# Start of a linear-attention and feed-forward kernel: products in TensorE's waits, state steps moved between engines, job 2 a slot later

## The diff under test

Both attention jobs ahead of the first block are touched, and job 2.

- `warm_up` products, whose results nobody reads, are made at five more places of TensorE's list.
- The first state step of jobs 0 and 1, a copy, is made on ScalarE (`see_first`); their last step is made later on VectorE (`end_first_states`), behind both masks and the first low result. TensorE waits for both of those steps before the first low picks, which write into the banks that they read.
- The decays of job 0 come in two transfers, one issued by SyncE, one by ScalarE.
- Job 2 is at slot 4, not 3. Its scan, inversions and chained decays stand elsewhere in VectorE's list, and so do the first two `make_low`.
- The fourth weight cast stands behind the casts of the picked rows.

```diff
-EARLY_SLOTS = (3, 8, 12, 16, 20, 24, 30, 34, 37, 40)
+EARLY_SLOTS = (4, 8, 12, 16, 20, 24, 30, 34, 37, 40)
...
+        def decay_count(d):
+            return load_count(d, 1) + (16 if d % NB == 0 else 0)
+
+        def first_decays(u):
+            to = decay_of(0).rearrange("p (u c) -> p u c", u=2)
+            return to[:, u, 0:2 * 2 * SEG], qkd[0, u, :, 2 * HTOK:2 * HTOK + 2 * 2 * SEG]
...
         def steps_after(d):
-            return sum((6, 6, 5)[place(e)[1]] for e in range(d + 1))
+            if d < FIRST_JOBS:
+                return 4 * (d + 1)
+            return sum((6, 6, 5)[place(e)[1]] for e in range(d + 1)) - FIRST_JOBS
...
                 for hf, c0, n, at in parts:
+                    if d == 0:
+                        sp.dma_start(*first_decays(0)).then_inc(decay_loaded[nb], 16)
+                        continue
...
+            def see_first(d):
+                act.wait_ge(updates_ready, d + 1)
+                act.wait_ge(masks_ready, MASKS_MADE)
+                nc.scalar.copy(state_in[:, d % 2, 1, :, 0, 0:DH], updates_of(d, 0)[:, :, 0]).then_inc(first_seen, 1)
...
+            nc.scalar.dma_start(*first_decays(1)).then_inc(decay_loaded[0], 16)
             make_picks()
             copy_turned(0)
             cast_weights(0, 0)
+            see_first(0)
             copy_turned(1)
             cast_weights(1, 0)
+            see_first(1)
             cast_weights(2, 0)
             make_high_y(0)
-            cast_weights(3, 0)
             make_high_y(1)
             for k in PICK_ORDER:
                 cast_picked(k)
+            cast_weights(3, 0)
...
-                dve.wait_ge(decay_loaded[d % NB], load_count(d, 1))
+                dve.wait_ge(decay_loaded[d % NB], decay_count(d))
...
-                    stepped(nc.vector.tensor_copy(seen(0, 1), updates_of(d, 0)[:, :, 0]))
+                    if d < FIRST_JOBS:
+                        dve.wait_ge(first_seen, d + 1)
+                    else:
+                        stepped(nc.vector.tensor_copy(seen(0, 1), updates_of(d, 0)[:, :, 0]))
...
-                if not last_unit(d):
+                if not last_unit(d) and d >= FIRST_JOBS:
                     stepped(nc.vector.tensor_tensor(now, seen(1, 1), updates_of(d, 1)[:, :, 1], ALU.add))
...
+            def end_first_states():
+                nonlocal steps_done
+                for d in range(FIRST_JOBS):
+                    now = state[:, pairs_of(d):pairs_of(d) + 2, :]
+                    nc.vector.tensor_tensor(now, state_in[:, d % 2, 1, :, 1, 0:DH], updates_of(d, 1)[:, :, 1],
+                                            ALU.add).then_inc(state_steps, 1)
+                steps_done += FIRST_JOBS
...
             make_low_y(0)
-            scan_decay(2)
+            end_first_states()
             make_low_y(1)
             for k in PICK_ORDER:
                 copy_picked(k)
+            scan_decay(2)
+            make_low(0)
             invert(2, LATER)
-            make_low(0)
+            chain_decays(2)
+            make_low(1)
             invert(2, EARLIER)
-            chain_decays(2)
             for slot in range(SLOTS):
-                if slot + 1 < SLOTS:
+                if 0 < slot < SLOTS - 1:
                     make_low(slot + 1)
...
-                pe.wait_ge(state_steps, steps_after(d) - (1 if d < FIRST_JOBS else 0))
+                pe.wait_ge(state_steps, steps_after(d))
+                if d < FIRST_JOBS:
+                    pe.wait_ge(first_seen, d + 1)
...
             update_states(0)
+            warm_up(2, o_ps[0])
             turn_keys(1)
+            warm_up(2, o_ps[0])
             update_states(1)
             score(1)
+
+            pe.wait_ge(scores_masked, 2)
+            warm_up(1, s_ps[0])
             attend(0)
+
+            warm_up(2)
             attend(1)
...
-            for x, to, done in ((x_hi, picked_high, picked), (x_lo, picked_low, low_picked)):
-                pick_rows(0, 0, x, to, done)
-                pick_rows(0, 1, x, to, done)
+            pick_rows(0, 0, x_hi, picked_high, picked)
+            pick_rows(0, 1, x_hi, picked_high, picked)
+
+            pe.wait_ge(state_steps, steps_after(FIRST_JOBS - 1) + FIRST_JOBS)
+            pick_rows(0, 0, x_lo, picked_low, low_picked)
+            pick_rows(0, 1, x_lo, picked_low, low_picked)
```

More of the change, by code:

```diff
@@ L256, in feed_forward_on_attention @@
         state_steps = sem("state_steps")
+        first_seen = sem("first_seen")
         scores_ready = sem("scores_ready")
```

## What the kernel has to compute

```python
# q, k, v, alpha: (4, 8, 768, 48)
state = np.zeros((B, H, D, D))
for t in range(S):
    state = alpha[:, :, t, :, None] * state + np.einsum('bhd,bhe->bhde', k[:, :, t], v[:, :, t])
    y[:, :, t] = np.einsum('bhd,bhde->bhe', q[:, :, t], state)
x = y.transpose(0, 2, 1, 3).reshape(3072, 384)
h = x @ w_in                         # (384, 2048)
x = np.maximum(0.01 * h, h) @ w_out  # (2048, 384)
h = x @ w2_in
x = np.where(h > 0, h, np.exp(np.minimum(h, 0)) - 1) @ w2_out
```

## Baseline

| | before |
|---|---|
| time, median of 3 | 882.63 us (881.75 to 884.72) |
| the profiled execution: time, span | 882.45 us, 880.5 us |
| PE busy | 871.6 us, 99% |
| DVE busy | 494.4 us, 56% |
| ACT busy | 298.4 us, 34% |
| POOL busy | 71.5 us, 8% |
| chain that ended last | PE 97%, DVE 2% |
| HBM read, written | 38.62 MB, 9.44 MB |

### Profiler output for the unedited kernel

The page is one execution under the profiler, slowest core; times in us unless marked ns, Lnnn a source line. Parts: engine busy times, 40 slices in busy tenths (PEclk is TensorE's granted clock), DMA queues, the critical chain, the costliest instruction groups (busy, mean ns, idle before and its releaser), DMA issues.

```text
span 880.5 us, 16785 instructions
## 1 busy us (share of the span) xinstructions
PE 871.6 (99%) x6822; PEld 731.6 (83%) x6822; DVE 494.4 (56%) x924; ACT 298.4 (34%) x571; POOL 71.5 (8%) x76
## 2 busy tenths in 40 slices
PE   7999999999999999999999999999999999999998
PEld 6999988888888888888888888888888888888886
DVE  8898786675665566632132655454454454444443
ACT  4543233223323322322444422333333332333322
POOL 8330000000000000000165300000000000000000
PEclk8999999999999999999999999999999999999999
DMA  8673423223312222200233200200200200200101
GB/s 244 194 215 90 97 65 84 67 54 93 89 53 87 50 52 58 88 10 10 79 102 90 89 1 1 72 1 0 73 1 1 71 1 1 73 1 0 37 1 36
DMA packets 50427, 53.46 MB, mean 61 GB/s; under 512 B 8880, under 2 KB 44080, under 8 KB 50352
## 3 DMA queue, kind: packets, MB, share of 16 engines
q1 hardware_dynamic: 47232, 39.39, 16.1%
q0 software_dynamic: 2560, 12.58, 4.7%
q10 hardware_dynamic: 560, 0.43, 0.2%
HBM read 38.62 MB, written 9.44 MB: 55 GB/s over the span
## 4 chain that ended last, share of the span: by engine, by line
PE 97%; DVE 2%; DMA 0%; ACT 0%; issue 0%; DVEq 0%
PE h_ps L1099 15%; PE o_ps L1114 15%; PE o_ps L1116 15%; PE o_ps L1115 15%; PE h_ps L1101 15%; PE h_ps L1100 15%; PE s_ps L1040 2%; PE s_ps L972 1%; PE s_ps L1066 1%; PE a_ps L983 1%; DVE q_k_decay L762 1%; PE s_ps L1012 0%; PE a_ps L1012 0%; PE h_ps L1012 0%; DMA q_k_decay<-qkd 0%; DVE w_lo L778 0%
## 5 line engine op out<-in xcount | busy, mean ns | idle before, releaser
L885 DVE TENSOR_TENSOR g_lo<-g,g_hi 128x512 fp32r<-128x512 f32 (+1 forms) x208 | 135.6, 652 | 232.9 <-ACT g_hi L648 98.4
L1099 PE MATMUL h_ps<-x_hi,w_hi 128*128 128x512 f32 (+1 forms) x624 | 236.4, 379 | 0.0
L1114 PE MATMUL o_ps<-g_hi,w_hi 128*128 128x512 f32 (+1 forms) x624 | 234.4, 376 | 0.0
L1116 PE MATMUL o_ps<-g_hi,w_lo 128*128 128x512 f32 (+1 forms) x624 | 232.8, 373 | 0.0
L1101 PE MATMUL h_ps<-x_hi,w_lo 128*128 128x512 f32 (+1 forms) x624 | 232.7, 373 | 0.0
L1100 PE MATMUL h_ps<-x_lo,w_hi 128*128 128x512 f32 (+1 forms) x624 | 232.7, 373 | 0.0
L1115 PE MATMUL o_ps<-g_lo,w_hi 128*128 128x512 f32 (+1 forms) x624 | 232.7, 373 | 0.0
L1114 PEld LDWEIGHTS o_ps<-g_hi,w_hi 128*128 128x128 f32 x624 | 117.5, 188 | 21.4
L1099 PEld LDWEIGHTS h_ps<-x_hi,w_hi 128*128 128x128 f32 x624 | 117.6, 188 | 21.1 <-DVE x_lo L850 0.2
L1101 PEld LDWEIGHTS h_ps<-x_hi,w_lo 128*128 128x128 f32 x624 | 117.6, 188 | 21.0
L1116 PEld LDWEIGHTS o_ps<-g_hi,w_lo 128*128 128x128 f32 x624 | 117.5, 188 | 21.0
(11 more groups left out here) (110 smaller groups left out, 462.8 us busy)
## 6 DMA issues: line engine op xcount, KB each, us to landing
w_raw<-w_layers POOLq DMA_DIRECT2D x32, 384.0 KB, 4.0
q_k_decay<-qkd SPq DMA_DIRECT2D x32, 224.0 KB, 4.1
x_raw<-x_mid SPq DMA_DIRECT2D x6, 768.0 KB, 5.7
x_mid<-y_out SPq DMA_DIRECT2D x5, 768.0 KB, 4.2
q_k_decay<-qkd SPq DMA_DIRECT2D x16, 227.5 KB, 3.1
q_k_decay<-qkd SPq DMA_DIRECT2D x32, 112.0 KB, 2.7
v_t<-v_pairs SPq DMA_DIRECT2D x16, 192.0 KB, 4.2
x_raw<-y_pair SPq DMA_DIRECT2D x64, 48.0 KB, 2.0
```

The costliest lines, as they stand in the source:

```text
L885: nc.vector.tensor_tensor(g_lo[:, j % G_SLOTS, 0:n], g[:, s, 0:n], g_hi[:, j % G_SLOTS, 0:n].bitcast(F32), ALU.subtract).then_inc(g_lo_rea ...
L1099: mm(ps, w_hi[:, m, cols], x_hi[:, blk % 2, k, 0:n], start=(k == 0), stop=False)
L1114: mm(ps, w_hi[:, m, cols], g_hi[:, s, 0:n], start=(m == 0), stop=False)
L1116: last = mm(ps, w_lo[:, m, cols], g_hi[:, s, 0:n], start=False, stop=(m == STEPS - 1))
```

## Timing with the edit

Change in run time: +0.24%.

| | before | after |
|---|---|---|
| time, median | 882.54 us (20 runs) | 884.71 us (20 runs, 883.17 to 887.65) |
| ratio, 95% interval | | 1.0024 (1.0018 to 1.0030) |
| the profiled execution: time, span | 882.45 us, 880.5 us | 885.38 us, 883.6 us |
| first feed-forward product begins | 24.02 us | 21.71 us |
| product 4 begins | 30.71 us | 31.31 us |

The kernel is 0.24% slower, about 2.1 us (1.6 to 2.6). TensorE starts the feed-forward 2.31 us earlier and has lost all of that, and 1.5 us more, when it reaches product 6.

The account below looks back on a forecast made before the run. TensorE bounds the kernel, 871.6 of 880.5 us busy. A 3 us earlier feed-forward start, capped at 1.4 us by GpSimd's low weights, keeps 1.2 us: 882.6 - 1.2 = 881.4 us, range 879.2 to 883.6.

Parts of the forecast that it names:

- The lower clock in the first jobs, and its cure: Second attend and picks, 18.21 to about 24.0 us: products in the gaps keep TensorE's clock, gaining at most 2.9 us.
- The start, 3 us earlier: First feed-forward product near 21, not 24 us; gains from clock, VectorE chain and split load do not all add.
- The four state steps off VectorE's chain: Before the feed-forward, VectorE's chain loses two copies and two last steps, 4 x 0.28 = 1.1 us.
- The split first load: First load, split, ahead of the feed-forward: perhaps 0.3 us gained.
- The cap by the scan: GpSimd's fourth low weight, waiting for job 2's scan, ends near 27.2 us; product needed it at 28.55: gain at most 1.4 us.
- That can take the rest; I keep 1.2 us: Ahead of TensorE's slot 4: reload at 27.4 us, not 25.3, and job 2's scaling behind its cast; 1.2 us gain kept.
- the strongest way to the other side: Reload lands 2 us later, scaling ends near 37 us, job 2's scores wait: 883.9 us.

## Review

### Why the prediction was wrong

The forecast was 881.4 us, 1.2 us faster, and at most 883.6; measured were 884.71 us, 2.1 us slower. The main cause is the scan of job 2, moved behind the picked copies: GpSimd's third and fourth low weights wait for it, and what hangs on them comes late. With GpSimd's wait for the scan taken away alone the kernel took 882.51 us against 882.88 of before in the same runs (ratio 0.9998), and with the scan put back alone 883.11 against 882.87 us (ratio 0.9998 too); with the scan moved alone, the kernel before became 0.32% slower (885.41 us). Product j, below, is the first of the two of feed-forward step j.

- **The lower clock in the first jobs, and its cure: right in kind, less than half in size.** The forecast put half of 5.8 us, at most 2.9 us, on keeping the clock; the added products are worth 1.35 us. The granted clock stays at 1.00 from 10 to 25 us. Without the seven added products it fell to 0.82 and 0.50 again, and the first feed-forward product began 1.35 us later.
- **The start, 3 us earlier: it was 2.31 us.** The four state steps off VectorE's chain brought what they promised: the second mask began at 16.24 us, not 17.38, 1.14 us earlier. The split first load, put at 0.3 us, brought nothing: the first scan began at 3.85 us, before at 3.83. And the third weight's cast, which stands ahead of the first high result, began at 17.41 us, 0.4 us later than before, since its DMA landed later; TensorE then waited 0.43 us for the low result behind that cast.
- **The cap by the scan: right mechanism, mis-sized.** The forecast had the scan end near 22.5 us, the fourth low weight near 27.2, and a cap of 1.4 us on the gain. They ended at 23.57 and 28.25 us, each 1.1 us later, and product 3 began at 28.31 us, only 0.24 us earlier than before. Of the 1.1 us, 0.7 follow from the start, which came that much later than forecast. The forecast had TensorE 1.4 us ahead at this point, and it was 0.24 us ahead.
- **VectorE's own delay was left out.** The first low parts of g now run beside GpSimd's late low weights, and the two engines hold each other up. A subtraction of 128x256 elements that took 0.42 us before took 1.82 us, and a tiny product 0.86 us instead of 0.10. The low weight of step 4 came at 30.37 us, not 28.79, and product 4 waited 0.58 us for it. From there on the kernel is slower than before.
- **"That can take the rest; I keep 1.2 us" is the step that failed.** It priced all that comes behind the cap at 0.2 us (1.4 less 1.2). Measured, TensorE lost 1.75 us between product 3 and product 6: from 0.24 us ahead to 1.51 us behind the kernel before. Of these, 0.84 us were lost up to product 4, at VectorE's low weight, and 0.91 us behind it, at job 2's scores.

  The reload of the eighth weight's buffer was issued at 28.55 us (before 25.32, forecast 27.4), landed at 33.63, was cast, and its low part was begun at 34.60; only then came job 2's scaling, to 36.9 us. The scores waited 0.89 us. The forecast had named exactly this as the strongest way to the other side, with scaling near 37 us and 883.9 us, and yet its range ended at 883.6. It should have been in the sum: the forecast's own numbers had the reload shifted by 2.1 us, and in VectorE's new list the scaling, 1.4 us of work, stands behind the low weight that waits for this reload, where before it stood ahead of it.

  But the scaling's place behind the reload isn't needed for the loss. With job 2 back at slot 3, where the scaling stands ahead of that low weight, the scores waited 0.82 us all the same, for a VectorE list that was 1.3 us late, and product 6 began only 0.25 us earlier than in the kernel after, as had everything from product 2 on. So the slot chooses which wait the scores meet, that for the reload (0.89 us) or that for VectorE's list (0.82 us). The first comes from GpSimd's late low weights: with GpSimd's wait for the scan taken away and job 2 at slot 4, the scores waited for nothing. The second doesn't: with that wait gone and job 2 at slot 3, the scores still waited 0.8 us.
- **Job 2 a slot later** isn't a cost by itself. Put back to slot 3 alone, the kernel took 884.23 us, 0.5 us less than the 884.71 (ratios to before 1.0020 and 1.0024, with intervals that overlap); with GpSimd's wait gone, slot 3 was 1.1 us worse than slot 4 (883.65 against 882.51 us; these intervals overlap too), of which 0.46 us in the profiles is a third weight that landed later.

What stays open: why the medians are up to 0.5 us further apart than the spans and TensorE's last products (1.6 us), and why the third weight landed at times from 17.0 to 18.6 us in these profiles. And no kernel here kept the 2.3 us of the start. With the wait gone, the last product began 0.66 us earlier than before, and 1.10 us went into a wait for VectorE's low weight of step 4, behind two inversions of 1.77 us; whether another order of that list would keep them wasn't tried.

### What to carry to other kernels

When an operation is moved back in one engine's list, look up every semaphore that it signals, not only the consumers that the change is about: the scan's 1.2 us cost nothing where they stood, but GpSimd waited for them, and behind GpSimd a DMA of 5 us. When a forecast finds an early gain and two later engines that can take it, follow each to the instruction of the bottleneck that needs it and write down the time there; an amount that is "kept" without such a time is a guess. Taking away the wait that ended last may give little back, as another can stand right behind it. A short wait in front of the bottleneck doesn't mean a cheap one: slower work ahead of it can fill the gap, as it did at the low clock.

### What the hardware showed

VectorE and GpSimd held each other up, in both directions. In the kernel after, a subtraction on VectorE that begins while GpSimd is at its low weight (23.72 to 25.53 us) ends 0.28 us after it. VectorE's timeline of this kernel:

```profile
23.99 1.82 DVE L922 TENSOR_TENSOR g_lo<-g,g_hi 128x256 fp32r<-128x256 f32 x1 [0.42 <-ACT g_hi L663]
25.74 1.76 DVE L787 RECIPROCAL q_k_decay<-running 112x260 f32<-112x260 f32 x1
27.42 0.86 DVE L776 TENSOR_TENSOR chunk_decay<-running 112x2 f32<-112x2 f32 x1
```

The reciprocal between them overlapped GpSimd's next low weight (26.40 to 28.25 us) and took its usual 1.76 us, and the product of two columns behind it ended with that low weight, at 28.28. With GpSimd's wait for the scan taken away, it was GpSimd's turn: its low weight, begun at 22.65 us during the scan, took 2.47 us instead of 1.83. The Trainium skill's "SBUF — State Buffer", section "Who interferes with whom", says that a VectorE instruction with two SBUF inputs contends with a GpSimd instruction that reads SBUF, that the port pair they share is an exclusive lock for which issue order decides who blocks, and that a VectorE instruction with at most one SBUF input, outside the two-port modes, doesn't contend. By that rule the trace agrees: 1.82 us against 0.42 for two inputs, 1.76 against 1.77 for one.

In the kernel before, the granted clock fell to 0.50, the lower of the two levels (1.2 of 2.4 GHz), from 15 to 20 us, behind five microseconds in which TensorE was busy for 3.13. In the kernel after it was busy for 4.70 of them, and the clock stayed at 1.00. The Trainium skill's "TensorE: Matmul & The Clock Gate", section "What's actually happening", has the array throttled by default and released by activity. The profiles of the kernel before, of the kernel after without its added products, and of the kernel after agree with that (busy 3.13, 3.20 and 4.70 us; clock behind it 0.50, 0.50 and 1.00).

A transfer of 227.5 KB split over two queues landed no earlier: the scan that waits for it began at 3.85 instead of 3.83 us.
